# ReLU passes of a bias stage dealt to three engines in a pattern of six steps, in a kernel of attention and two expert layers

## What was changed

The four blocks of a step are dealt out by a string of the six-step pattern SHARES (V VectorE, S ScalarE, P GpSimd), so that over 36 steps VectorE has 30 blocks (36 before), ScalarE 66 (72) and GpSimd 48 (36); `rest` gets a second column for steps with two GpSimd blocks, and the rings of VectorE and GpSimd get one buffer more. The table is scaled in place. ScalarE does a dummy activation before it waits for the table. The loads of v for units 0 and 1, of q and k for unit 1, and of phi and alpha are issued at the end of the bias stage; TensorE's attention no longer waits for phi. TensorE starts the first scores when 34 of 36 moves are done.

```diff
@@ -40,7 +40,10 @@
 STEPS_A = SEQ // ROWS_A
 STEPS_A_TILE = P // ROWS_A
 OUT_RING = 6
-VECTOR_RING, SCALAR_RING, POOL_RING = 3, 6, 4
+VECTOR_RING, SCALAR_RING, POOL_RING = 4, 6, 5
+SHARES = ("VSPS", "PSPS", "VSPS", "VVPS", "PSPS", "VSPS")
+RESTS = ("P.P.", "..P.")
+LATE_STEPS = 2
...
+    def blocks(self, engine):
+
+        return [(s, c) for s in range(STEPS_A) for c in range(GROUPS) if SHARES[s % len(SHARES)][c] == engine]
+
+    def count(self, engine, s):
+
+        return sum(SHARES[t % len(SHARES)].count(engine) for t in range(s + 1))
+
+    def rest_of(self, s):
+        k = RESTS.index(SHARES[s % len(SHARES)].replace("V", ".").replace("S", "."))
+        return self.rest[:, k:k + 1]
+
...
         sp.dma_start(self.params[:], d.small).then_inc(self.params_in, 16)
         for k, cols in enumerate((slice(TABLE_CUT, TABLE_COLS), slice(0, TABLE_CUT))):
-            sp.dma_start(self.table[:, cols], d.table[:, cols]).then_inc(self.table_in[k], 16)
+            sp.dma_start(self.u[:, cols], d.table[:, cols]).then_inc(self.table_in[k], 16)
         sp.dma_start(ak.qk_raw[0][:], d.qk[0]).then_inc(ak.qk_in[0], 16)
         for s in range(STEPS_A):
             if s == 4:
                 sp.dma_start(keep.consts[:], d.consts).then_inc(keep.consts_in, 16)
-                sp.dma_start(keep.phi[:], d.phi.rearrange("(t p) s -> p t s", p=P)).then_inc(keep.consts_in, 16)
-                sp.dma_start(keep.alpha[:], d.alpha).then_inc(keep.alpha_in, 16)
-            if s in (16, 24):
-                sp.dma_start(ak.v[s // 24][:], d.v[s // 24]).then_inc(ak.v_in[s // 24], 16)
-            if s == 20:
-                sp.dma_start(ak.qk_raw[1][:], d.qk[1]).then_inc(ak.qk_in[1], 16)
             store(s)
             t, ready = divmod(s, STEPS_A_TILE)
             if ready == 4 and t > 0:
@@ -439,28 +449,34 @@
         load_bias_pair(sp, ak, d.bias, 0, PAIRS - 1)
         self.stored_wait(sp, STEPS_A)
         load_bias_pair(sp, ak, d.bias, 0, PAIRS)
+        sp.dma_start(ak.v[0][:], d.v[0]).then_inc(ak.v_in[0], 16)
+        sp.dma_start(ak.qk_raw[1][:], d.qk[1]).then_inc(ak.qk_in[1], 16)
+        sp.dma_start(ak.v[1][:], d.v[1]).then_inc(ak.v_in[1], 16)
+        sp.dma_start(keep.phi[:], d.phi.rearrange("(t p) s -> p t s", p=P)).then_inc(keep.phi_in, 16)
+        sp.dma_start(keep.alpha[:], d.alpha).then_inc(keep.alpha_in, 16)
 
     def gpsimd(self, pool, ak):
-        def floor_log(s):
-            self.tables_wait(pool, s, 2)
-            if s >= POOL_RING:
-                pool.wait_ge(self.res_made, s - POOL_RING + 1)
-            pool.tensor_scalar(self.pool_hid[s % POOL_RING][:], self.window(s, 2), LARGEST,
-                               self.floor[:, self.row_col(s, 2)], ALU.min, ALU.max).then_inc(self.hid_by_pool, 1)
-
+        def floor_log(n, s, c):
+            self.tables_wait(pool, s, c)
+            if n >= POOL_RING:
+                pool.wait_ge(self.res_made, mine[n - POOL_RING][0] + 1)
+            pool.tensor_scalar(self.pool_hid[n % POOL_RING][:], self.window(s, c), LARGEST,
+                               self.floor[:, self.row_col(s, c)], ALU.min, ALU.max).then_inc(self.hid_by_pool, 1)
+
+        mine = self.blocks("P")
         set_signs(pool, ak)
         pool.wait_ge(self.shift_made, 2)
         pool.wait_ge(self.u_made, 1)
-        for s in range(STEPS_A):
-            floor_log(s)
-            if s == 8:
+        for n, (s, c) in enumerate(mine):
+            floor_log(n, s, c)
+            if n == 10:
                 split_q_high(pool, ak, 0)
-            if s == 14:
+            if n == 18:
                 split_k_high(pool, ak, 0)
-            if s == 20:
+            if n == 26:
                 split_k_low(pool, ak, 0)
-            if s == 26:
-                pool.wait_ge(self.hid_by_pool, s + 1)
+            if n == 34:
+                pool.wait_ge(self.hid_by_pool, n + 1)
                 split_q_low(pool, ak, 0)
...
     def tensor(self, pe):
@@ -469,12 +485,14 @@
             if s >= 3:
                 pe.wait_ge(self.moved, s - 2)
             if s == 2:
-                pe.wait_ge(self.rest_made, 1)
-            pe.wait_ge(self.hid_by_vector, s + 1)
-            pe.wait_ge(self.hid_by_scalar, 2 * s + 2)
-            pe.wait_ge(self.hid_by_pool, s + 1)
-            hid = (self.vector_hid[s % VECTOR_RING], self.scalar_hid[2 * s % SCALAR_RING],
-                   self.pool_hid[s % POOL_RING], self.scalar_hid[(2 * s + 1) % SCALAR_RING])
+                pe.wait_ge(self.rest_made, 3)
+            for engine, made in (("V", self.hid_by_vector), ("S", self.hid_by_scalar), ("P", self.hid_by_pool)):
+                when(pe, made, self.count(engine, s))
+            ring = {"V": self.vector_hid, "S": self.scalar_hid, "P": self.pool_hid}
+            hid = []
+            for c in range(GROUPS):
+                engine = SHARES[s % len(SHARES)][c]
+                hid.append(ring[engine][self.blocks(engine).index((s, c)) % len(ring[engine])])
             for half in range(2):
                 for c in range(GROUPS):
                     last = pe.matmul(self.res[s % 3][HIDDEN * c:HIDDEN * (c + 1), half, 0:HALF], self.w2s,
@@ -482,44 +500,57 @@
             last.then_inc(self.res_made, 1)
 
         pe.wait_ge(self.params_in, 16)
-        pe.matmul(self.res[2][2 * HIDDEN:3 * HIDDEN, 0, 0:1], self.w2s, self.b1_col,
-                  start=True, stop=True).then_inc(self.rest_summed, 1)
+        for c in (0, 2):
+            pe.matmul(self.res[2][HIDDEN * c:HIDDEN * (c + 1), 0, 0:1], self.w2s, self.b1_col,
+                      start=True, stop=True).then_inc(self.rest_summed, 1)
         for s in range(STEPS_A):
             heads(s)
-        pe.wait_ge(self.moved, STEPS_A)
+        pe.wait_ge(self.moved, STEPS_A - LATE_STEPS)
+
+    def late_wait(self, pe, k):
+
+        pe.wait_ge(self.moved, STEPS_A - LATE_STEPS + k)
 
     def scalar(self, act):
+        act.wait_ge(self.one_set, 1)
+        act.activation(self.one[:], self.one[:], ACT.Relu).then_inc(self.warmed, 1)
         act.wait_ge(self.shift_made, 1)
         act.wait_ge(self.u_made, 1)
-        for s in range(STEPS_A):
-            for c in (1, 3):
-                n = 2 * s + c // 2
-                self.tables_wait(act, s, c)
-                if n >= SCALAR_RING:
-                    act.wait_ge(self.res_made, (n - SCALAR_RING) // 2 + 1)
-                act.activation(self.scalar_hid[n % SCALAR_RING][:], self.window(s, c), ACT.Relu,
-                               bias=self.shift[:, self.row_col(s, c)]).then_inc(self.hid_by_scalar, 1)
+        mine = self.blocks("S")
+        for n, (s, c) in enumerate(mine):
+            self.tables_wait(act, s, c)
+            if n >= SCALAR_RING:
+                act.wait_ge(self.res_made, mine[n - SCALAR_RING][0] + 1)
+            act.activation(self.scalar_hid[n % SCALAR_RING][:], self.window(s, c), ACT.Relu,
+                           bias=self.shift[:, self.row_col(s, c)]).then_inc(self.hid_by_scalar, 1)
...
     def vector(self, dve):
         def make_u(k, cols):
             dve.wait_ge(self.table_in[k], 16)
-            dve.tensor_scalar(self.u[:, cols], self.table[:, cols], self.w1_col, None, ALU.mult).then_inc(self.u_made, 1)
+            dve.tensor_scalar(self.u[:, cols], self.u[:, cols], self.w1_col, None, ALU.mult).then_inc(self.u_made, 1)
 
         def relu(s):
-            self.tables_wait(dve, s, 0)
-            if s >= VECTOR_RING:
-                dve.wait_ge(self.res_made, s - VECTOR_RING + 1)
-            dve.tensor_scalar(self.vector_hid[s % VECTOR_RING][:], self.window(s, 0), self.shift[:, self.row_col(s, 0)],
-                              0.0, ALU.add, ALU.max).then_inc(self.hid_by_vector, 1)
+            for c in range(GROUPS):
+                if (s, c) not in mine:
+                    continue
+                n = mine.index((s, c))
+                self.tables_wait(dve, s, c)
+                if n >= VECTOR_RING:
+                    dve.wait_ge(self.res_made, mine[n - VECTOR_RING][0] + 1)
+                dve.tensor_scalar(self.vector_hid[n % VECTOR_RING][:], self.window(s, c),
+                                  self.shift[:, self.row_col(s, c)], 0.0, ALU.add,
+                                  ALU.max).then_inc(self.hid_by_vector, 1)
...
-                              self.res[s % 3][:, :, 0:HALF], self.row_scales[:, s:s + 1], self.rest[:], ALU.mult,
+                              self.res[s % 3][:, :, 0:HALF], self.row_scales[:, s:s + 1], self.rest_of(s), ALU.mult,
...
+        mine = self.blocks("V")
+        dve.memset(self.one[:], 1.0).then_inc(self.one_set, 1)
...
-        dve.wait_ge(self.rest_summed, 1)
-        strip = slice(2 * HIDDEN, 3 * HIDDEN)
-        dve.tensor_scalar(self.rest[strip], self.res[2][strip, 0, 0:1], -8.0, None, ALU.mult).then_inc(self.rest_made, 1)
-        dve.wait_ge(self.rest_made, 1)
+        dve.wait_ge(self.rest_summed, 2)
+        for k, c in ((0, 0), (0, 2), (1, 2)):
+            strip = slice(HIDDEN * c, HIDDEN * (c + 1))
```

(21 more changed lines are left out.)

## The program it belongs to

```python
scores = scale * np.matmul(q, k.transpose(0, 1, 3, 2))          # 4 x 8 x 576 x 576, head size 64
psi_rel = np.log1p(np.abs(rel)); psi_i = np.log1p(np.maximum(pos[:, None], 1.0))
x = (psi_rel / psi_i)[..., None]
bias = np.maximum(x @ w1 + b1, 0.0) @ w2                        # hidden size 32, one value per head
attn = softmax(scores + bias.transpose(2, 0, 1)[None])
x = (attn @ v) as 2304 tokens x 512
h = x @ w_in;  x = (np.maximum(h, 0) + alpha * np.minimum(h, 0)) @ w_out    # 512 -> 2048 -> 512
# then soft routing of the tokens to 32 slots of 8 experts (phi, w1, w2) and back
```

## Baseline

| | |
|---|---|
| time, median of 3 | 837.8 us (834.57 to 838.23) |
| profiled execution, its own time / span | 838.76 us / 837.0 us |
| PE, PEld, DVE busy | 790.4 (94%), 625.0 (75%), 469.6 us (56%) |
| ACT, POOL busy | 324.0 (39%), 176.6 us (21%) |

### Profiler output for the unedited kernel

One profiled execution on the slowest core, in us unless ns is written; L12 is line 12 of the kernel. 1 busy time (PEld: TensorE's weight loads), 2 busy tenths in 40 slices (PEclk: granted clock), 3 DMA queues, 4 the chain that ended last, 5 costly groups with the idle time before them and its releaser, 6 DMA issues. The chain is left out here.

```text
span 837.0 us, 13594 instructions
## 1 busy us (share of the span) xinstructions
PE 790.4 (94%) x5202; PEld 625.0 (75%) x5202; DVE 469.6 (56%) x951; ACT 324.0 (39%) x657; POOL 176.6 (21%) x112
## 2 busy tenths in 40 slices
PE   6879999999999999999999999999999999987877
PEld 2337777777777777889999999999999999843234
DVE  6997666766676776776533533533544444353213
ACT  7967565565656665332211211211211211152212
POOL 5774345434553350010100100100100000000000
PEclk9999999999999999999999999999999999997985
DMA  6899344236225401610100100100000038831998
GB/s 185 257 334 348 137 164 156 76 110 239 77 103 174 129 17 51 189 39 1 38 0 1 38 2 1 38 0 1 1 1 1 1 120 268 290 127 47 362 349 273
DMA packets 52480, 99.26 MB, mean 119 GB/s; under 512 B 6208, under 2 KB 22336, under 8 KB 50368
## 3 DMA queue, kind: packets, MB, share of 16 engines
q1 hardware_dynamic: 52416, 98.39, 35.3%
HBM read 82.97 MB, written 15.41 MB: 118 GB/s over the span
## 5 line engine op out<-in xcount | busy, mean ns | idle before, releaser
L989 ACT ACTIVATE g_hi<-g 128x384 fp32r<-128x384 f32 x96 | 50.4, 525 | 302.3 <-DVE g L954 302.3
L950 DVE TENSOR_SCALAR neg<-h,alpha 128x384 f32<-128x384 f32 x96 | 59.3, 618 | 181.6 <-PE h L915 181.4
L915 PE MATMUL h<-x_hi,w_in_hi 128*128 128x384 f32 x384 | 129.7, 338 | 0.9 <-DVE nmax L772 0.9
L915 PE MATMUL h<-x_hi,w_in_lo 128*128 128x384 f32 x384 | 129.1, 336 | 0.0
L915 PE MATMUL h<-x_lo,w_in_hi 128*128 128x384 f32 x384 | 129.0, 336 | 0.0
L821 ACT ACTIVATE prob<-prob,nmax 128x576 f32<-128x576 f32 x128 | 98.4, 769 | 60.3 <-DVE nmax L772 59.7
L930 PE MATMUL y<-w_out_hi,g_hi 128*128 128x512 f32 x288 | 112.8, 392 | 0.6 <-DVE g_lo L960 0.6
L930 PE MATMUL y<-w_out_lo,g_hi 128*128 128x512 f32 x288 | 112.2, 390 | 0.0
L930 PE MATMUL y<-w_out_hi,g_lo 128*128 128x512 f32 x288 | 112.1, 389 | 0.0
L772 DVE CUSTOM_DVE_ANT_0 prob<-scores,bias 128x576 f32<-128x576 f32 x128 | 93.0, 755 | 27.9 <-PE scores L695 21.1
L695 PE MATMUL scores<-k_hi,q_st 128*128 128x288 f32 x336 | 98.0, 317 | 5.8 <-DVE nmax L772 4.7
(11 more groups left out here) (135 smaller groups left out, 1255.5 us busy)
## 6 DMA issues: line engine op xcount, KB each, us to landing
expert_weights<-moe_w_dram SPq DMA_DIRECT2D x24, 1024.0 KB, 8.0
qk_raw<-qk_dram SPq DMA_DIRECT2D x16, 1184.0 KB, 6.4
expert_weights<-moe_w_dram SPq DMA_DIRECT2D x16, 512.0 KB, 8.9
bias_rows<-out_sb SPq DMA_DIRECT2D x24, 288.0 KB, 3.8
v<-v_dram SPq DMA_DIRECT2D x16, 320.0 KB, 3.1
bias<-bias_rows SPq DMA_DIRECT2D x16, 288.0 KB, 3.7
x_raw<-inverses SPq DMA_DIRECT2D x12, 384.0 KB, 5.0
out_dram<-xx SPq DMA_DIRECT2D x18, 256.0 KB, 3.2
```

What stands on the lines that cost most here:

```text
L915: last = pe.matmul(self.h[n % 3][:, 0:MLP_CHUNK], weights.in_tile(part, f, kt), x[:, kt, :], start=kt == 0 and x is keep.x_hi and part is ...
L950: dve.tensor_scalar(self.neg[n % 2][:], bank, 0.0, keep.alpha[:, f:f + 1], ALU.min, ALU.mult).then_inc(self.neg_made, 1)
L989: act.activation(self.g_hi[n % 3][:], self.g[n % 2][:], ACT.Copy).then_inc(self.g_hi_made, 1)
```

## Forecast, written ahead of the run

VectorE was taken to pace the bias stage and TensorE the attention. Unit 1 starts at 57.8 + 5.6 + 0.6 + 6.7 + 8.0 = 78.7 us, so attention runs 6.6 us later: 844.5 us, range 838.5 to 849.5.

## Timing with the edit

| | before | after |
|---|---|---|
| time, median (range) | 837.83 us (834.57 to 838.23) | 847.25 us (846.2 to 848.76) |
| profiled execution, its own time / span | 838.76 / 837.0 us | 846.28 / 844.5 us |

A forecast was written before the change was run, and what follows sets the result against it.

The forecast's parts named there:

- A stall in series behind the stage, passed on whole: Start of unit 1 in attention: TensorE waits some 10 us for late q and k; attention runs 6.6 us later.
- The size: Whole kernel: 844.5 us, 838.5 to 849.5, with a chance of 0.81 of being slower by over 0.5%.
- The end of the bias stage: VectorE's last move: about 3.3 us earlier, at 57.8 us in place of 61.11.
- slower passes: VectorE's ReLU in the bias stage: six fewer save some 4 us, 2 us given back as GpSimd is busier.
- the hidden table load: ScalarE, ahead of the first matmul: the table load of 1.28 us no longer delays its first pass.
- The landing: Unit 1's q and k behind the bias stage: 6.7 us from issue to landed, as for unit 2's load before.
- The other terms: Around unit 1's landing: 5.6 us from last move to issue, 0.6 for v, then 8.0 us of GpSimd splits.
- A slow restart of TensorE: After the wait: first matmuls may be slow (0.69 against 0.41 us); a later tile waiting less may give that back.
- The way to a kernel that is no slower: Stage 8 us shorter, landing 5 us: about 837 us, or 833; chances 0.11 within 0.5%, 0.08 faster.

## Review

### Why the prediction was right in direction and short in size

The main cause is the moved load of unit 1's q and k. In the kernel before it was issued between the stores of the bias stage, GpSimd began to split it at 55.78 us, while the stage still ran, and was done at 64.17 us, 7.9 us ahead of its first use. In the changed kernel it is issued behind the last bias load, and TensorE, which takes unit 1's scores in program order, stands still for 11.54 us until GpSimd has split it. With this one load put back and everything else of the change kept, the kernel took 836.21 us (before: 837.5 us on the same chip). The kernel before with nothing but the late loads (this one, v, phi and alpha) took 849.72 us. So the late loads are enough for the loss without the new dealing, and of them it is the load of q and k that makes it, as v, phi and alpha stayed late in the kernel of 836.21 us.

- **A stall in series behind the stage, passed on whole: right.** The forecast was a chain (last move, issue, landing, four splits, scores) and a shift that reaches the end nearly whole. The trace shows that chain, with 11.54 us of idle TensorE, where some 10 us were forecast, and over eight kernels the time moved with the start of unit 1's scores: by 9.4 us for 9.97, by 4.2 for 4.22, by 12.2 for 12.31.
- **The size: too small, 6.7 us (844.5 us) for the 9.4 us measured (847.25 us).** Two terms of the sum were mis-sized, by 1.8 us each, and they stand in series, so that unit 1's scores started at 82.02 us and not at 78.7:
  - *The end of the bias stage*, forecast at 57.8 us, was 59.56 us (before: 61.11). Six passes fewer at 0.725 us less 2 us given back to slower passes, and 1.3 us for the hidden table load, were to bring 3.3 us. VectorE's ReLU work fell only from 26.0 to 24.8 us, as one pass went from 0.725 to 0.842 us (30 x 0.117 = 3.5 us given back, not 2). The hidden table load was sized nearly right: the first move came 1.12 us earlier (8.91 us against 10.03). What is left for the passes is 0.4 us, where 2 us were forecast. The new dealing by itself, run without the dummy activation, without the early scores and with the loads in their old places, took 838.54 us against 837.5 us, with the last move at 61.39 us: no gain.
  - *The landing*, forecast at 6.7 us after the load of the next unit in the kernel before, took 8.5 us (65.52 to 74.00), and 8.4 us in the kernel before with only the loads moved. The row that was taken as a model had other loads around it: in the changed kernel v of unit 0 is ahead of the load, and v, phi, alpha and the next unit's q and k are issued within 2.2 us behind it. Neighbours ahead can stretch a landing by that much. In the changed kernel with unit 1's q and k put back, the next unit's load stood right behind two loads of v, phi and alpha and took 8.4 us; with those put back too it took 6.65 us. How much of the stretch in the changed kernel comes from the load ahead and how much from those behind was not tried.
  - The other terms held: from the last move to the issue 5.96 us (forecast 6.2), and the splits 8.0 us (forecast 8.0).
- **A slow restart of TensorE: named, but put at nothing.** The forecast offset it against shorter waits later. The trace shows the granted clock at 0.50, the lower of the two levels, from the wait until 4 us after it, and scores matmuls of 0.44 us in place of 0.29 us; from unit 1's first scores to the last of all it took 1.27 us longer than before. With matmuls put into the wait the clock stayed at 1.00 and that stretch took 254.15 us, not longer than the 254.78 us before. Nothing was given back within the attention. Behind it the lag shrank from 11.2 us at the last scores to 10.7 us where the expert weights are issued, in one profile each, and the times differ by 9.4 us; where that is won back is open. The Trainium skill, in "TensorE: Matmul & The Clock Gate", section "What's actually happening", has the clock at half rate after idleness and at full rate after sustained work; the trace agrees, with 0.50 in the wait and 0.98 from 86 to 90 us.
- **The way to a kernel that is no slower did not come about.** It needed the stage to end 8 us earlier and a landing in 5 us; it ended 1.55 us earlier, and the landing took 8.5 us.

Why moving passes from VectorE to GpSimd freed so little can be read from the two engines' timelines. VectorE and GpSimd, the changed kernel (start, duration), a split and the ReLU that meets it, then the same pair in the kernel before:

```profile
31.47 2.86 POOL L329 TENSOR_TENSOR k_lo<-qk_raw,k_hi 128x1152 fp32r<-128x1152 f32 x1
33.31 1.34 DVE L540 TENSOR_SCALAR vector_hid<-log_by_unit,shift 128x576 f32<-128x576 f32 x1
...
```

```profile
32.06 2.85 POOL L326 TENSOR_TENSOR k_lo<-qk_raw,k_hi 128x1152 fp32r<-128x1152 f32 x1
33.12 2.10 DVE L512 TENSOR_SCALAR vector_hid<-log_by_unit,shift 128x576 f32<-128x576 f32 x1
```

In both, the ReLU ends 0.3 us behind the end of GpSimd's instruction (34.65 against 34.33 us; 35.22 against 34.91), however early it began, while the shortest pass of either kernel takes 0.50 us. That is so throughout: every pass of over 0.52 us, 20 of 36 in the kernel before and 24 of 30 in the changed one, ends 0.31 to 0.33 us behind the end of a GpSimd instruction. The other passes take 0.50 to 0.52 us. The move, which reads PSUM, stays at 0.86 to 0.88 us throughout. So a pass given to GpSimd is paid for in part by the passes that VectorE keeps. This is read from the timelines; no run changed GpSimd's work alone. The Trainium skill says, in "SBUF — State Buffer", section "Who interferes with whom", that a VectorE tensor_scalar in its two-port mode and a GpSimd instruction exclude each other for the whole instruction; by that rule a ReLU begun beside a split would end only behind it, and the trace agrees, with 1.34 and 2.10 us for what takes 0.50 us alone.

### What to carry to other kernels

A load that was early because its landing and its preparation on a slow engine were hidden must keep its place when it is moved "to the end": add issue, landing and preparation behind the new place (here 6.0 + 8.5 + 8.0 us) and compare with the first in-order use (about 11 us after the last move). Take a landing time from a row with the same queue around it, not only the same size. And when passes go from VectorE to GpSimd, count only the part of a pass that is not given back by the passes that then run beside GpSimd; here the dealing alone left nothing (838.54 us against 837.5).

### What the runs showed of the hardware beyond what was expected

- Beside GpSimd one and the same ReLU of VectorE takes from 0.50 to 2.24 us: the mean is 0.725 us with GpSimd at 36 blocks and 0.842 us with 48.
- The first table load of ScalarE takes 1.28 us, and the activation behind it starts at once (in the kernel before 4.98 + 1.28 = 6.26 us, first activation at 6.28; in the changed one 0.72 + 1.28 = 2.00, at 2.02).
- The clock fell in a wait of 4.38 us too: in the kernel with q and k ahead of the last bias loads the granted clock was 0.50 when TensorE resumed at 72.05 us, 0.71 from 76 to 78 us and 1.00 from 78 us on.
- It also fell where TensorE was mostly busy: from 40 to 50 us, in the bias stage, the granted clock was 0.85 in the kernel before, with TensorE busy for 7.60 of 10 us, and 1.00 in the changed one, with 7.12 us.
